# Attention before a gated layer and a mixture of experts: the order in which transposed probability tiles are made

## The diff under test

The order of the eight units becomes `T0 T1 T2A T3A T2B T3B TJA TJB`. On TensorE `T2A` goes ahead of a pair's first scores, `T3A` behind the second scores, `T2B` and `T3B` together behind the third scores, and `TJA` and `TJB` together ahead of the k preparation. ScalarE and VectorE follow: the parts of `T1` are made in the iteration of their own pair, ScalarE's exponentials of tile 3 come ahead of `hi` of `T0`, that of the joint tile behind `hi` of `T1`, and VectorE's reciprocals of tile 2 come ahead of the joint tile's maximum. Beats of the next layer's work shift by up to one place in the queues.

```diff
--- before.py
+++ after.py
@@ -66,9 +66,9 @@
     J, INVERSIONS = 4, 4
 
     BOTH = None
-    UNIT = [(0, BOTH, 0, 1), (1, BOTH, 0, 2), (2, 0, 0, 3), (2, 1, 0, 3), (3, 0, 0, 4), (3, 1, 0, 4),
+    UNIT = [(0, BOTH, 0, 1), (1, BOTH, 0, 2), (2, 0, 0, 3), (3, 0, 0, 4), (2, 1, 0, 3), (3, 1, 0, 4),
             (J, BOTH, 0, 3), (J, BOTH, 3, 5)]
-    T0, T1, T2A, T2B, T3A, T3B, TJA, TJB = range(TURNS)
+    T0, T1, T2A, T3A, T2B, T3B, TJA, TJB = range(TURNS)
 
     PA, PZ = (0, P), {2: 0, 3: P, J: 2 * P}
     ZW = 2 * P + 64
@@ -314,33 +314,33 @@
                 beat = BEATS * n
                 output(n - 2, 0)
                 with_act(act, beat, qk_ps)
-                hi(n - 1, T1)
+                hi(n - 1, T2A)
                 exp(n, 0, 0)
                 exp(n, 0, 1)
-                with_act(act, beat + 1, qk_ps)
-                hi(n - 1, T2A)
+                hi(n - 1, T3A)
                 exp(n, 1, 0)
                 exp(n, 1, 1)
+                with_act(act, beat + 1, qk_ps)
+                output(n - 2, 1)
                 with_act(act, beat + 2, qk_ps)
-                output(n - 2, 1)
                 with_act(act, beat + 3, qk_ps)
                 hi(n - 1, T2B)
-                hi(n - 1, T3A)
+                hi(n - 1, T3B)
                 prep(2 * n + 2)
                 with_act(act, beat + 4, qk_ps)
-                hi(n - 1, T3B)
-                with_act(act, beat + 5, qk_ps)
                 exp(n, 2, 0)
                 exp(n, 2, 1)
                 hi(n - 1, TJA)
+                hi(n - 1, TJB)
+                with_act(act, beat + 5, qk_ps)
+                prep(2 * n + 3)
                 with_act(act, beat + 6, qk_ps)
-                hi(n - 1, TJB)
-                prep(2 * n + 3)
                 with_act(act, beat + 7, qk_ps)
+                exp(n, 3, 0)
+                exp(n, 3, 1)
                 hi(n, T0)
-                exp(n, 3, 0)
+                hi(n, T1)
                 with_act(act, beat + 8, qk_ps)
-                exp(n, 3, 1)
                 exp(n, J, 0)
                 with_act(act, beat + 9, qk_ps)
 
@@ -395,36 +395,36 @@
                 beat = BEATS * n
                 row_max(n, 0)
                 with_dve(dve, beat, qk_ps)
+                plus_eps(n - 1, 3)
+                lo(n - 1, T2A)
                 row_max(n, 1)
-                lo(n - 1, T1)
+                inverse(n - 1, 3)
                 with_dve(dve, beat + 1, qk_ps)
-                lo(n - 1, T2A)
-                plus_eps(n - 1, 3)
-                inverse(n - 1, 3)
+                lo(n - 1, T3A)
                 with_dve(dve, beat + 2, qk_ps)
                 plus_eps(n, 0)
+                row_max(n, 2)
                 inverse(n, 0)
-                row_max(n, 2)
                 with_dve(dve, beat + 3, qk_ps)
                 lo(n - 1, T2B)
-                lo(n - 1, T3A)
+                lo(n - 1, T3B)
                 with_dve(dve, beat + 4, qk_ps)
                 prep(2 * n + 2)
-                with_dve(dve, beat + 5, qk_ps)
-                lo(n - 1, T3B)
                 row_max(n, 3)
-                with_dve(dve, beat + 6, qk_ps)
                 lo(n - 1, TJA)
                 lo(n - 1, TJB)
+                with_dve(dve, beat + 5, qk_ps)
+                with_dve(dve, beat + 6, qk_ps)
+                prep(2 * n + 3)
                 with_dve(dve, beat + 7, qk_ps)
-                prep(2 * n + 3)
+                plus_eps(n, 1)
+                inverse(n, 1)
                 row_max(n, J)
                 with_dve(dve, beat + 8, qk_ps)
-                plus_eps(n, 1)
-                inverse(n, 1)
                 lo(n, T0)
                 plus_eps(n, 2)
                 inverse(n, 2)
+                lo(n, T1)
                 with_dve(dve, beat + 9, qk_ps)
 
         @block.tensor
@@ -470,7 +470,7 @@
                 if not exists(n):
                     return
                 j, h, c0, c1 = UNIT[i]
-                pe.wait_ge(norm_ok, EXPS * n + (2, 4, 5, 6, 7, 8, 9, 9)[i])
+                pe.wait_ge(norm_ok, EXPS * n + (2, 4, 5, 7, 6, 8, 9, 9)[i])
                 after(pe, pt_lo, TURNS * n + i - 1)
                 at = 0
                 for head in (0, 1) if h is BOTH and j != J else (h,):
@@ -526,31 +526,31 @@
             prep(1)
             for n in range(PAIRS + 2):
                 beat = BEATS * n
+                transposes(n - 1, T2A)
                 scores(n, 0)
                 scores(n, 1)
+                transposes(n - 1, T3A)
                 with_pe(pe, beat, exp_ok, pt_lo)
-                transposes(n - 1, T2A)
                 output(n - 2, 1)
                 with_pe(pe, beat + 1, exp_ok, pt_lo)
+                scores(n, 2)
                 with_pe(pe, beat + 2, exp_ok, pt_lo)
-                scores(n, 2)
                 transposes(n - 1, T2B)
-                transposes(n - 1, T3A)
+                transposes(n - 1, T3B)
+                prep(2 * n + 2)
                 with_pe(pe, beat + 3, exp_ok, pt_lo)
-                prep(2 * n + 2)
+                scores(n, 3)
+                transposes(n - 1, TJA)
+                transposes(n - 1, TJB)
                 with_pe(pe, beat + 4, exp_ok, pt_lo)
-                transposes(n - 1, T3B)
-                scores(n, 3)
+                prep(2 * n + 3)
                 with_pe(pe, beat + 5, exp_ok, pt_lo)
-                transposes(n - 1, TJA)
-                prep(2 * n + 3)
-                transposes(n - 1, TJB)
-                with_pe(pe, beat + 6, exp_ok, pt_lo)
                 scores_joint(n)
-                with_pe(pe, beat + 7, exp_ok, pt_lo)
                 transposes(n, T0)
                 transposes(n, T1)
+                with_pe(pe, beat + 6, exp_ok, pt_lo)
                 output(n - 1, 0)
+                with_pe(pe, beat + 7, exp_ok, pt_lo)
                 with_pe(pe, beat + 8, exp_ok, pt_lo)
                 with_pe(pe, beat + 9, exp_ok, pt_lo)
 
```

## The program it belongs to

```python
def _attn_ref(q, k, v):                       # B, H, S, D = 4, 8, 576, 64
    scale = 1.0 / np.sqrt(D)
    scores = scale * np.matmul(q, k.transpose(0, 1, 3, 2))
    # block-causal mask, blocks of 64
    scores = np.where(block_i >= block_j, scores, -1000000000.0)
    scores = scores - np.max(scores, axis=-1, keepdims=True)
    attn = np.exp(scores)
    attn = attn / (np.sum(attn, axis=-1, keepdims=True) + 1e-09)
    return np.matmul(attn, v).astype(np.float32)

def reference(**kwargs):
    attn_out = _attn_ref(q, k, v)
    x = attn_out.transpose(0, 2, 1, 3).reshape(B * S, H * D)   # 2304 x 512
    x = _moe_ref(x, w_gate, w_val, w_out)                      # gated layer, width 1536
    return _moe2_ref(x, domain_probs, w1, w2)                  # 4 experts, width 1024, weighted sum
```

## Baseline

| what | value |
|---|---|
| median of 3 runs | 1380.47 us (1380.29 to 1382.31) |
| the profiled execution, its own time | 1382.2 us |
| span of its records | 1380.4 us |
| granted TensorE clock, mean | 0.999 |
| PE, DVE, ACT, POOL busy | 98%, 62%, 51%, 31% |
| chain that ended last: PE | 95% |
| on lines 1068 to 1070 (products behind the attention) | 28% each |
| on line 479 (the transposes) | 3% |

### One profiled run, no edit

One profiled execution on the slowest core, in us unless ns is written; L12 is line 12 of the kernel. 1 busy time (PEld: TensorE's weight loads), 2 busy tenths in 40 slices (PEclk: granted clock), 3 DMA queues, 4 the chain that ended last, 5 costly groups with the idle time before them and its releaser, 6 DMA issues.

```text
span 1380.4 us, 21390 instructions
## 1 busy us (share of the span) xinstructions
PE 1355.2 (98%) x7736; PEld 1254.4 (91%) x7736; DVE 860.8 (62%) x1375; ACT 705.6 (51%) x1378; POOL 423.0 (31%) x582
## 2 busy tenths in 40 slices
PE   7999999999999999999999999999999999999999
PEld 5888879999989898999999898989899999989897
DVE  5999985774647363867755554737677546455362
ACT  5999995653524252646634442425466435344241
POOL 3787874541122021215410221202144202122100
PEclk9999999999999999999999999999999999999999
DMA  4548631222153131322231542212222213121302
GB/s 100 140 132 182 171 88 65 77 87 82 56 132 96 55 90 33 108 77 76 84 99 30 125 106 77 69 54 91 79 77 83 87 31 108 45 80 59 92 9 84
DMA packets 190217, 117.84 MB, mean 85 GB/s; under 512 B 63872, under 2 KB 168352, under 8 KB 190112
## 3 DMA queue, kind: packets, MB, share of 16 engines
q1 hardware_dynamic: 187120, 111.41, 28.4%
q0 software_dynamic: 1792, 4.76, 2.1%
q10 hardware_dynamic: 1200, 0.30, 0.1%
HBM read 102.27 MB, written 14.16 MB: 84 GB/s over the span
## 4 chain that ended last, share of the span: by engine, by line
PE 95%; DVE 2%; ACT 1%; issue 1%; POOL 0%; DMA 0%; SPq 0%; ACTq 0%; DVEq 0%; POOLq 0%
PE pb L1068 28%; PE pb L1069 28%; PE pb L1070 28%; PE pt L479 3%; PE ov L505 3%; PE st L450 3%; PE ov L502 1%; DVE pzl L382 1%; PE st L465 1%; PE ov L521 1%; ACT pzh L302 1%; DVE xcl L682 0%; ACT probs L286 0%; DVE nmax L364 0%; DMA qn<-in_q_dram 0%
## 5 line engine op out<-in xcount | busy, mean ns | idle before, releaser
L1068 PE MATMUL pb<-xch,ul 128*128 128x384 f32 x1176 | 395.2, 336 | 4.5 <-DVE xcl L682 2.3
L1070 PE MATMUL pb<-xch,uh 128*128 128x384 f32 x1176 | 393.3, 334 | 0.0
L1069 PE MATMUL pb<-xcl,uh 128*128 128x384 f32 x1176 | 393.0, 334 | 0.0
L844 POOL TENSOR_TENSOR us<-ura 128x256 f32<-128x256 f32 x84 | 65.8, 783 | 838.0 <-DVE ul L777 822.2
L1068 PEld LDWEIGHTS pb<-xch,ul 128*128 128x128 f32 x1176 | 220.8, 188 | 9.9 <-issue 4.5
L1070 PE MATMUL pb<-ch,rh 128*128 128x512 f32 x576 | 224.6, 390 | 0.0
L1069 PE MATMUL pb<-cl,rh 128*128 128x512 f32 x576 | 224.5, 390 | 0.0
L1068 PE MATMUL pb<-ch,rl 128*128 128x512 f32 x576 | 224.0, 389 | 0.0
L1069 PEld LDWEIGHTS pb<-xcl,uh 128*128 128x128 f32 x1176 | 220.8, 188 | 0.9
L1070 PEld LDWEIGHTS pb<-xch,uh 128*128 128x128 f32 x1176 | 220.7, 188 | 0.0
L956 DVE TENSOR_TENSOR cl<-craw,ch 128x512 fp32r<-128x512 f32 x132 | 94.0, 724 | 107.8 <-ACT ch L891 107.4
(11 more groups left out here) (126 smaller groups left out, 2296.6 us busy)
## 6 DMA issues: line engine op xcount, KB each, us to landing
ura<-in_moe_w_dram SPq DMA_DIRECT2D x96, 256.0 KB, 3.1
craw<-in_moe_w_dram SPq DMA_DIRECT2D x96, 256.0 KB, 2.8
ura<-in_moe_w_gate_dram SPq DMA_DIRECT2D x36, 256.0 KB, 3.2
x1d<-halves SPq DMA_DIRECT2D x32, 288.0 KB, 2.7
ura<-in_moe_w_val_dram SPq DMA_DIRECT2D x36, 256.0 KB, 3.2
craw<-in_moe_w_out_dram SPq DMA_DIRECT2D x36, 256.0 KB, 2.9
out_dram<-mixed SPq DMA_DIRECT2D x18, 256.0 KB, 2.1
qn<-in_q_dram SPq DMA_DIRECT2D x32, 128.0 KB, 2.6
```

The source lines that it names most:

```text
L844: nc.gpsimd.tensor_tensor(us[:, 0, :], a21, a22, ALU.add).then_inc(us_ok, 1)
L1068: nc.tensor.matmul(acc, lhs[1], rhs[0], start=start, stop=False, skip_group_check=True)
L1069: nc.tensor.matmul(acc, lhs[0], rhs[1], start=False, stop=False, skip_group_check=True)
L1070: return nc.tensor.matmul(acc, lhs[0], rhs[0], start=False, stop=stop, skip_group_check=True)
```

## A guess before measuring

It took TensorE, VectorE and ScalarE as nearly full together, so only short stalls between stages could go: 0.19 us in some 15 pairs, 2.9 us, 1380.5 - 2.9 = 1377.6 us, range 1373.0 to 1382.5.

## On the chip

About level: a run takes 0.26% less time than it did.

| | before | after |
|---|---|---|
| median of 12 runs | 1381.37 us (1380.29 to 1382.86) | 1377.52 us (1377.04 to 1378.76) |
| ratio, 95% interval | | 0.9974 [0.9966, 0.9981] |
| span of the profiled execution | 1380.4 us | 1375.6 us |

The change made the kernel 3.85 us (0.28%) faster by the medians. The two profiled spans differ by more, 4.8 us, because the profiled execution of before (1382.2 us) was 0.8 us above its own median. Up to the first scores of pair 1 it is 0.60 us behind that of after, and from 22 to 25 us, at the start of pair 1, its granted clock was 0.50 (1.2 in place of 2.4 GHz), where that of after stayed at 1.00.

The account below looks back on a forecast made before the run.

Parts of the forecast that it names:

- head 1's fourth tile would no longer wait 0.28 us: In the transposes, standing second instead of third, it takes a bank filled earlier; the 0.28 us wait per pair goes.
- the next pair's first transposes would gain 0.1 us: With the joint tile ahead of the k preparation in one run, a further 0.1 us a pair was reckoned.
- half of the 0.38 us: Of the 0.28 + 0.1 us in each pair, about half was booked as gain, 0.19 us.
- ScalarE's waits for its transposes: 5.6 us, 22 times; set against the gain, with ScalarE's slack at most 12 - 10.62 us.
- some 15 pairs: Pairs over which the gain of 0.19 us each was taken, 2.9 us in all.
- the drain neither gains nor loses: At the passage into the next layer, no change in time was reckoned.
- Its way to a slower kernel: First transposes ahead of scores wait for GpSimd's probability scaling, 0.3 us in 16 pairs, making 1385 us; slower had chance 0.22.
- the way of the change: The kernel was predicted to get faster, chance 0.50, against 0.28 within 0.2% and 0.22 slower.

## Review

### Why the prediction was right on the time, and where its reasons were not

**The main cause.** The median fell by 3.85 us, from 1381.37 to 1377.52. What brought it is that the fourth tile of a pair's first head is transposed earlier, so that no unit waits for a bank that its own run has just filled and VectorE has one low part less to make before the next pair may start: with the fourth tiles of both heads put back where they were, and the rest of the change kept, the kernel took 1388.29 us. The gain comes in three parts, by starts on TensorE or by a run: pairs 2 to 14 together 1.11 us (161.19 us before, 160.08 after); the last pair up to the transposes behind its scores 1.14 us (9.48 against 8.34); and the drain into the next layer 1.44 us (with the last two iterations put back alone the kernel took 1378.96 us; the size is good to some tenths). They make 3.7 us. Of pair 1 the traces tell nothing: it was 0.16 us shorter, but before it ran in part at half the clock.

**What holds a pair.** Not one engine but a ring of two. Before and after, VectorE works without a gap from the third tiles' row maximum to the joint tile's first low part (the string); then the next pair's first transposes may start, 0.69 to 0.70 us behind the start of that low part; then TensorE does its outputs, scores and transposes up to the next third scores. The change takes one low part (0.67 us by starts) out of VectorE's string, because head 0's fourth tile is now transposed behind the second scores, where VectorE still idles ahead of the third scores; and it puts that tile's transposes into TensorE's part of the ring (with them taken out again that part was 0.38 us shorter; the last 0.1 us of the 0.5 was not tried). From the run of transposes behind the third scores to the next pair's first transposes it is 5.54 us before and 4.88 after (0.66 less); from there back to the run, 6.82 before and 7.31 to 7.33 after (0.5 more). That leaves 0.17 us: 12.36 became 12.19 us. Each row of the table sets a kernel against another:

| version | string, us | against | string longer by | pair, us | pair longer by |
|---|---|---|---|---|---|
| before | 4.74 | | | 12.36 | |
| unit order exchanged, nothing moved | 5.08 | before | 0.34 | 12.71 | 0.35 |
| after | 4.07 | before | -0.67 (+0.5 on TensorE) | 12.19 | -0.17 |
| both heads' fourth tiles put back | 5.08 | after | 1.01 (-0.38 on TensorE) | 12.82 | 0.63 |
| head 1's fourth tile behind the q preparation | 4.23 | after | 0.16 | 12.34 | 0.15 |
| a small VectorE operation added | 4.14 | after | 0.07 | 12.28 | 0.09 |

The sums alone prove little, as the parts of a pair add up to the pair in any kernel; that the ring holds it is shown by the last row, where nothing but VectorE's string was touched and the pair grew with it (the step at the first transposes went from 0.36 to 0.44 us), and by the waits of 0.27 (before) and 0.22 us (after) at the first transposes. In the second, fourth and fifth rows the string holds waits for ScalarE's high parts (0.25 and 0.25 us, 0.17 and 0.25 us, 0.20 us), so there ScalarE has a part in it too. With both fourth tiles put back the first transposes don't wait (0.14 us behind the last joint scores), and TensorE's own wait of 0.63 us for a bank holds the pair. With the joint scores ahead of the k preparation the string stayed 4.07 us and the pair took 13.12: the outputs waited 0.97 us for the low part of k.

**Point by point.**

- The forecast said that head 1's fourth tile would no longer wait 0.28 us for a bank that its own run had filled. Right: such waits made 3.4 us between 30 and 190 us before, and none are left. Exchanging the order alone made the wait 0.63 us and the kernel 1385.63 us, so it is the place of the third unit that counts, not its name. The Trainium skill's page "Perfetto Trace Analysis", under "Optimizing Tensor Performance", wants independent groups to rotate through PSUM banks so that one's evacuation overlaps the next group's matmuls. The traces agree: with two banks the third unit of a run, whose bank was still being emptied, waited 0.28 us before and 0.63 us with the order alone exchanged, and after the change that wait is gone, while the next pair's first transposes still wait 0.22 us for VectorE to empty the joint tile's bank.
- It said that the next pair's first transposes would gain 0.1 us, as the joint tile's come earlier by one batch. Little of that: their step behind the joint scores went from 0.41 to 0.36 us, where 0.14 is the step without a wait. What they wait for is not the place of the joint tile's transposes in TensorE's queue but the end of VectorE's string.
- It booked half of the 0.38 us, 0.19 us a pair, and gave ScalarE's waits for its transposes as the reason. The size was near (0.17 in a regular pair), but the half was a guess that no row gave, so that it came out is luck, and the reason was wrong. Those waits fell from 5.6 to 2.8 us, and VectorE's string has no gap in either kernel, so they did not hold the pair. What took the gain back was TensorE's own added work in the ring. A wait at the k preparation for VectorE's low part of q is plain to see in the trace of after, a step of 0.39 us where 0.11 is the usual one, and looks like the place where the gain went; with head 1's fourth tile behind the q preparation that step was 0.16 us and the kernel took 1379.12 us, slower, and the wait stood 0.40 us long at the next pair's first transposes. It lay beside the ring.
- It took the gain over some 15 pairs to 2.9 us. This product missed: pairs 2 to 14 gave 1.11 us, 1.27 with pair 1, because four of them got longer, by 0.14, 0.06, 0.14 and 0.05 us (pairs 3, 10, 11 and 2), where 0.17 less was to be had; before, they had taken as long as their neighbours, but for pair 2. For pair 10 the trace has a likely cause, which no run tried: VectorE's small operation on the sums (128 x 2), which the change puts ahead of the joint tile's maximum, took 0.95 us (at 141.02 us) beside a GpSimd operation of the next layer of 1.51 us (at 140.43), and 0.15 us before, where it came behind that operation (143.82); head 0's third tile of the next pair then waited for a low part (143.31) and came 0.28 us later behind the first transposes than it does in a regular pair. The other three are open.
- It left out that the last pair differs. With no preparations behind the run of transposes to fill the time, the bank wait was 0.83 us there, and all of it went; that pair alone gave 1.14 us.
- It said that the drain neither gains nor loses. Wrong by about 1.4 us. Before, TensorE waited 1.16 us for ScalarE's copy behind head 1's fourth tile and 0.55 us for a low part of the joint tile, as units and products alternated late; after, the units are done sooner and both waits are absent (one of 0.35 us for GpSimd is new). With the last two iterations put back as before both came back, as 1.16 and 0.55 us.
- Its way to a slower kernel was that the first transposes, now ahead of the scores, might wait 0.3 us for GpSimd in each pair. They don't: GpSimd's releases of transposes make 0.2 us in 160 us.

So the forecast of 1377.6 us is near the measured 1377.5 by luck: two misses cancel in part, too much from the regular pairs, by 1.6 us or more, and nothing for the last pair's own wait and the drain, where about 2.6 us lay; the rest is that the forecast started from 1380.5 us, 0.9 us under the median of the 12 runs of before. It had the way of the change and the bank wait right.

The same page of the Trainium skill, under "Identifying Performance Opportunities", takes the occupancy of VectorE as a fair measure of how near it is to its roofline, and for TensorE not the matmuls' busy time. No run here measures either engine against such a limit. What the runs show is that neither busy share names what holds the pair: TensorE was busy 11.79 of 12 us and waited 0.22 us in each pair at the first transposes all the same, and VectorE had 0.83 of 12 us idle, yet 0.08 us added to its string lengthened the pair by 0.09.

### What to carry to other kernels

Where several engines are each nine tenths full, look for the ring (here: VectorE's string, the next pair's first transposes, TensorE's work up to the next third scores): follow one handover from pair to pair (here the start of one low part to the start of the next transposes, 0.69 us) and add up what lies on either side of it. A wait that a change opens may lie beside the ring, and a handover of constant length is no proof of a wait (with both fourth tiles put back it was 0.69 us and nothing waited): look at the step on the waiting engine too. One small operation added on the suspected side tells, by whether the period grows with it. And price the last turn and the drain apart from the steady turns: the filler that hides a wait in each turn is missing there, and two thirds of this gain lay in them.

### What the runs showed that was not expected

- A fill of 128 x 128 on VectorE had a record of 0.17 us, the next operation started 0.08 us behind it, and the string around it grew by 0.07 us: records of neighbours overlap here, so its cost is read from starts, not from lengths.
- A releaser can be named wrongly where two waits end together: with both heads' fourth tiles put back, the transposes that waited 0.63 us "for GpSimd" had had their tile scaled 1.6 us earlier (114.87 + 0.69 = 115.56, start at 117.17 us).
